# Feed-forward operands placed on other byte offsets in SBUF, some of them at 32 bytes past a multiple of 64

**Trace summary.** One profiled execution on the slowest core, in us unless ns is written; L12 is line 12 of the kernel. 1 busy time (PEld: TensorE's weight loads), 2 busy tenths in 40 slices (PEclk: granted clock), 3 DMA queues, 4 the chain that ended last, 5 costly groups with the idle time before them and its releaser, 6 DMA issues.

```text
span 982.3 us, 16478 instructions
## 1 busy us (share of the span) xinstructions
PE 976.4 (99%) x5407; PEld 905.6 (92%) x5407; DVE 673.0 (69%) x1128; ACT 461.7 (47%) x851; POOL 439.5 (45%) x435
## 2 busy tenths in 40 slices
PE   8999999999999999999999999999999999999998
PEld 6999999999999999999989898998989899898997
DVE  8988888888857555565986656565565655666555
ACT  7888888888454443444543323223332232322321
POOL 6578779997574462644543313133041330413100
PEclk9999999999999999999999999999999999999999
DMA  5665656662001011010020100101002010010002
GB/s 155 166 180 168 171 168 167 174 169 79 22 22 46 20 41 44 22 43 21 23 65 22 44 22 26 59 21 43 21 21 64 21 43 21 21 64 21 22 19 110
DMA packets 50918, 65.21 MB, mean 66 GB/s; under 512 B 5377, under 2 KB 32689, under 8 KB 50881
## 3 DMA queue, kind: packets, MB, share of 16 engines
q1 hardware_dynamic: 50592, 64.48, 22.8%
q10 hardware_dynamic: 240, 0.20, 0.1%
q0 software_dynamic: 48, 0.10, 0.0%
HBM read 43.87 MB, written 3.19 MB: 48 GB/s over the span
## 4 chain that ended last, share of the span: by engine, by line
PE 98%; DVE 1%; DMA 0%; ACT 0%; SPq 0%; issue 0%
PE ps L1719 36%; PE ps L1742 27%; PE ps L1750 14%; PE ps L1668 7%; PE ps L1638 6%; PE ps L1649 6%; PE ps L1600 2%; DMA k_raw<-in_kT 0%; DVE prob L1183 0%; DVE pT_lo L1190 0%; ACT prob L858 0%; PE ps L1609 0%; PE ps L1843 0%; SPq L252 0%; DVE k_hi L1294 0%; DVE bits_kq L1198 0%
## 5 line engine op out<-in xcount | busy, mean ns | idle before, releaser
L1719 PE MATMUL ps<-xq_hi,wu_hi 128*128 128x384 f32 x672 | 225.8, 336 | 0.0
L1719 PE MATMUL ps<-xq_lo,wu_hi 128*128 128x384 f32 x672 | 225.7, 336 | 0.0
L1719 PE MATMUL ps<-xq_hi,wu_lo 128*128 128x384 f32 x672 | 225.4, 335 | 0.0
L1403 DVE SCALAR_TENSOR_TENSOR acc<-ps,p_norm,acc 128x512 f32<-128x512 f32 x179 | 134.2, 750 | 98.9 <-PE ps L1742 98.2
L692 POOL TENSOR_TENSOR wu_lo<-wu_raw,wu_hi 128x768 fp32r<-128x768 f32 (+1 forms) x46 | 100.1, 2195 | 216.4 <-ACT wu_hi L904 216.4
L1742 PE MATMUL ps<-wd_hi,g_hi 128*128 128x512 f32 x382 | 150.1, 393 | 0.0
L1742 PE MATMUL ps<-wd_lo,g_hi 128*128 128x512 f32 x382 | 150.0, 393 | 0.0
L1742 PE MATMUL ps<-wd_hi,g_lo 128*128 128x512 f32 x382 | 149.0, 390 | 0.0
L1719 PEld LDWEIGHTS ps<-xq_hi,wu_lo 128*128 128x128 f32 x672 | 126.3, 188 | 4.3 <-DVE hb L1361 0.6
L1719 PEld LDWEIGHTS ps<-xq_lo,wu_hi 128*128 128x128 f32 x672 | 126.2, 188 | 4.2
L1719 PEld LDWEIGHTS ps<-xq_hi,wu_hi 128*128 128x128 f32 x672 | 126.3, 188 | 0.0
(11 more groups left out here) (142 smaller groups left out, 1757.6 us busy)
## 6 DMA issues: line engine op xcount, KB each, us to landing
wu_raw<-in_w SPq DMA_DIRECT2D x64, 128.0 KB, 2.7
wd_raw<-in_w SPq DMA_DIRECT2D x16, 512.0 KB, 3.4
q_raw<-in_qT SPq DMA_DIRECT2D x28, 192.0 KB, 3.2
k_raw<-in_kT SPq DMA_DIRECT2D x28, 192.0 KB, 3.3
wu_raw<-in_w_in SPq DMA_DIRECT2D x32, 128.0 KB, 2.5
wd_raw<-in_w_out SPq DMA_DIRECT2D x8, 512.0 KB, 3.6
v_raw<-in_vP SPq DMA_DIRECT2D x16, 192.0 KB, 2.8
inv_rows<-inv_dram SPq DMA_DIRECT2D x16, 192.0 KB, 3.3
```

Of the source, the lines that this page charges most:

```text
L1403: dve.scalar_tensor_tensor(out=part_of, in0=source, scalar=scale, in1=part_of, op0=ALU.mult, op1=ALU.add).then_inc(down_taken, 1)
L1719: mm = pe.matmul(to, w[:, wslot, k, :], x[:, xslot, k, :], start=start and k + m == 0, stop=k == 1 and m == 2, skip_group_check=not start)
```

**Timings so far.**

| what | value |
|---|---|
| median of 3 runs (lowest to highest) | 985.74 us (984.57 to 986.55) |
| the profiled execution, its own time | 984.1 us |
| its span | 982.3 us |
| PE (TensorE matmul) busy | 976.4 us, 99% |
| PEld (TensorE weight load) busy | 905.6 us, 92% |
| DVE, ACT, POOL busy | 673.0, 461.7, 439.5 us |
| chain that ended last | PE 98%, DVE 1% |
| granted TensorE clock | 1.0 |

**Computes.**

```python
mask = q_bucket[:, :, :, None] == k_bucket[:, :, None, :]
scores = np.where(mask, scale * np.matmul(q, k.transpose(0, 1, 3, 2)), -1000000000.0)
attn = softmax(scores)                 # with + 1e-09 in the denominator
x = np.matmul(attn, v)                 # 1536 tokens x 512
# stage 1: w_in 512x2048, w_out 2048x512
h = x @ w_in
x = (h - np.tanh(h)) @ w_out
# stage 2: four experts, w1 4x512x1024, w2 4x1024x512
for e in range(4):
    h = np.maximum(x @ w1[e], 0.0)
    out += p[:, e:e + 1] * (h @ w2[e])
```

**Patch.**

`home` now counts modulo 256 bytes in place of 512, and the targets differ. In each partition, modulo 64 bytes, everything named began at 0 before. After, these begin at 32 modulo 64: the whole input of the second batch (`xq_lo1`, `xq_hi1`, at 32), `wu_lo0` (224), `wu_hi1` (160), and the view of the second set of down weights that stage 2 reads (288, that is 32 modulo 256). The others stay on multiples of 64, at `xq0` 0, `wu_hi0` and `wu_lo1` 192, `wd` 128 in stage 1 and 0 for set 0 in stage 2, `g` 192. No instruction is added or removed.

```diff
-    LINE, ALIGN = 512, 32
+    LINE, ALIGN = 256, 32
...
-        WD_HOME = ((192, 320), (192, 320))
+        WD_HOME = ((128, 256), (128, 288))
...
         home(keep, "wu0", 192)
-        wu = [(keep("wu_hi0", [P, 7, 2, P], F32R), keep("wu_lo0", [P, 7, 2, P], F32R))]
+        wu_hi0 = keep("wu_hi0", [P, 7, 2, P], F32R)
+        home(keep, "wu_lo0", 224)
+        wu = [(wu_hi0, keep("wu_lo0", [P, 7, 2, P], F32R))]
...
-            home(later, "wu1", 192)
-            wu.append((later("wu_hi1", [P, 7, 2, P], F32R), later("wu_lo1", [P, 7, 2, P], F32R)))
+            home(later, "wu1", 160)
+            wu_hi1 = later("wu_hi1", [P, 7, 2, P], F32R)
+            home(later, "wu_lo1", 192)
+            wu.append((wu_hi1, later("wu_lo1", [P, 7, 2, P], F32R)))
             wd.append(down_weights(later, 1))
-            home(later, "xq1", 0)
+            home(later, "xq1", 32)
             xq.append(x_parts(1, later))
             g_hi, g_lo = [], []
-            for par, past in ((0, 0), (1, 0)):
+            for par, past in ((0, 192), (1, 192)):
                 home(later, f"g{par}", past)
```

**Predicted.** The prediction took the kernel, where changed, as bound by TensorE's matmul rate; 2088 touched matmuls at 1.3 ns save 2.7 us, so 985.7 - 2.7 = 983.0 us, between 974 and 989.

**After the run.** Run time went up by 0.72%.

The changed kernel takes 992.69 us (median of 6 runs, 991.92 to 992.88), the kernel before 985.79 us (6 runs, 984.25 to 986.55). The ratio is 1.0072, with a 95% interval of 1.0063 to 1.0082: slower by 0.7%, 6.9 us. The forecast was faster, 983.0 us. The six executions of the kernel before lie in two clusters (984.25 and 984.57, then 985.74 to 986.55 us), those of the changed kernel in one.

The account below looks back on a forecast made before the run.

Parts of the forecast that it names:

- where the change acts: Feed-forward matmuls: TensorE busy without a gap at full clock, none waiting, so only the distance between matmul starts counts.
- the few ns that each matmul takes beyond one cycle a column: Remainder per matmul start: 13 ns of 173 for 384 columns, 16 ns of 229 for 512; offsets act on it alone.
- The count of matmuls with an operand off the multiples of 64 bytes: About 1512 up matmuls and 576 stage-2 down matmuls touched, 2088 in all.
- the other moved homes change little: Changed homes that stay on multiples of 64 should change little; no size given.
- the sign of the effect on each of these matmuls: Touched feed-forward matmuls: starting moving-column and next-weight reads 32 bytes apart should ease collisions, so faster; chance 0.43.
- the 1.3 ns: Estimated gain on each touched matmul, out of the 13 to 16 ns remainder; 2.7 us in all.
- one price over all touched matmuls: The same 1.3 ns gain taken for all 2088 touched up and stage-2 down matmuls, all on the path.
- The rival that the prediction named: Operands starting off the 64-byte raster need a piece more, one cycle each: 0.9 us, 986.6 us; slower had chance 0.25.
- Its second form: New collisions come with the further piece, 2 ns or more on touched matmuls: 990 us; slower had chance 0.25.
- The upper bound of 989 us: Top of the forecast range for the whole kernel, 974 to 989 us.

**Why the prediction was wrong.**

The prediction had right where the change acts. The feed-forward is bound by the time from one matmul's start to the next one's, with no wait anywhere, and the operands' offsets change only the few ns that each matmul takes beyond one cycle a column (13 to 16 ns before). The profiled execution of the changed kernel is 8.2 us longer (6.9 us by the medians), and 6.3 of them lie between the starts of feed-forward matmuls. The count of matmuls with an operand off the multiples of 64 bytes, about 2088, was right, and so was that the other moved homes change little: with all homes on multiples of 64 the kernel took 984.66 us, ratio 0.9995 to the kernel before.

The step that failed is the sign of the effect on each of these matmuls. The prediction said that starting the moving operand and the weights 32 bytes apart would ease a collision of their reads, by an estimated 1.3 ns a matmul. It makes matmuls dearer: 6.3 us over 2088 is 3.0 ns more on each, on average. The kernel before held only one distance between them, modulo 256 bytes, so nothing told whether that was a good one or a bad one; the 1.3 ns rested on no row. From the kernel with all homes on multiples of 64 (984.66 us), each move off them alone costs: the second batch's x at 32 gave 989.39 us, the parts of the up weights 988.77 us, and the second down set's stage-2 view 986.99 us.

Spreading one price over all touched matmuls was wrong as well. Where x and the second weight set both moved, the ups lost only 0.9 ns each against the kernel before, and 0.4 ns against the one with all homes on multiples of 64; with either of the two moved alone the same ups lost 2.8 ns against the latter.

The main cause of the 0.7% is that the two operands that TensorE reads, moving columns and weights, now start differently against each other. In the blocks that mix the first batch with the second weight set, or the second batch with the first, and in the second set's stage-2 downs, the moving operand came to start 96 bytes past its stationary operand (the high part of the up weights, or the activations g), modulo 256, in place of 64. Those ups went from about 173.2 to 176.4 ns (3.3 us in all) and those downs from 229.6 to 233.7 ns (2.3 us). That it is the relative start, and not the distance of each operand from a multiple of 64, is shown by the kernel in which every operand of the feed-forward was 32 bytes off: 985.01 us, each kind of matmul within 0.15 ns of the kernel with all homes on multiples of 64.

The rival that the prediction named, one cycle for the further 64-byte piece of an operand that does not start at a multiple of 64, 986.6 us, is refuted by the same kernel. Its second form, new collisions of 2 ns and more, 990 us, was nearest, and was left at a quarter of the chances. The upper bound of 989 us lay below that rival's own 990: it allowed for about 1.6 ns on each touched matmul, where 3.0 turned up on average and 4.3 on a down matmul.

What stays open is the mechanism behind the list of cheap and dear distances, a distance being the start of the moving operand less that of the stationary one, modulo 256. Means from start to start, beyond the first six matmuls of a stretch of ups or of downs, from all kernels but the last one run, which is told behind the table, as is one entry of the changed kernel:

| distance, bytes modulo 256 | up, 384 columns, ns | stage-2 down, 512 columns, ns |
|---|---|---|
| 0 | 173.3 to 174.2 | 226.5 to 226.9 |
| 32 | 176.6 | 233.2 |
| 64 | 173.3 to 174.0 | 228.9 to 229.4 |
| 80, 112 | not run | 231.1 |
| 96 | 176.2 to 176.8 | 233.1 to 233.8 |
| 128 | 175.6 | not run |
| 160 | 173.4 to 174.1 | 233.0 |
| 192 | 174.2 | not run |
| 224 | 173.4 to 174.0 | 232.6 |

The table does not add up to a rule. In the changed kernel the ups of the second batch with the second set stand at 128 (high weights) and 96 (low), both dear in the table, and take 173.4 ns, as little as any. A kernel put together from entries that were cheap one by one (ups at 224, 160, 0 and 192, downs level) took 987.15 us and not 984; there the same ups, at distance 192, ran at 173.4 ns in stretches of 12 and at 176.7 ns in stretches of 24, and the first nine downs after a change from ups could stay uneven. So the distance alone does not fix the time. The matmuls just after a change, dearer than later ones of the same kind, suggest that what ran before counts too; how far it accounts for the rest is open, and so is whether the starts modulo more than 256 bytes count.

The Trainium skill, on its page "SBUF — State Buffer", section "A bandwidth-pool intuition that's wrong (but worth ruling out)", lists a second, independent read port for loading weights beside that of the moving operand. If that meant that the two reads never disturb each other, no relative start would matter. For these fp32r operands it does: the same down matmul took 228.9 and 233.2 ns with its moving operand 32 bytes apart and g in place. Whether the reads collide at a port or something else depends on both starts, no run shows.

**What to carry to other kernels.**

When matmuls follow each other without a gap, take the start of the moving operand relative to that of the weights as a parameter worth up to 4 ns a matmul (2% of one here), and change it one operand at a time; where a tensor meets two partners, an offset can be good for one and bad for the other. Measure the whole kernel: prices read off one placement did not carry over to the next. Read it as a time per stretch of equal matmuls in the chain, by kind, since a group's mean duration mixes the kinds (337 ns in place of 336 for the high parts of the ups). A profile that shows one placement only says how large the remainder is, not which way a move goes: give such a change even odds, and a range as wide as the remainder allows.

**What the runs showed of the hardware that was not expected.**

- Matmul times repeat to about half a ns at the same place in every turn of the loop (in one kernel 180.0 ns at a fixed position and 173.3 ns settled), so a difference of 1 ns by kind can be read from one profile.
- The settled times at their smallest, 173.3 ns for 384 columns and 226.7 ns for 512, differ by 53.4 ns for 128 columns, 0.417 ns or one cycle of 2.4 GHz each. The remainder beyond that is then the same for both lengths, 173.3 - 160 = 13.3 ns and 226.7 - 213.3 = 13.4 ns. The kernel before had that in its ups, but 16 ns in its downs; putting the down weights level with g took 0.9 us off, 983.94 us, ratio 0.9986 (0.9977 to 0.9995).
- Distances of 160 and 224 bytes are cheap for the ups of 384 columns (173.4 to 174.1 ns) and dear for the stage-2 downs of 512 (232.6 to 233.0 against 226.7 at best). Whether the number of columns makes the difference was not tested.
